# Turning and spreading the attention's row scales by transfers through DRAM

## The diff under test

For the first four tiles of each batch, `scale` now leaves gate / sum as two values per row in `row_inv`. SyncE stores the four values of each row (128 rows, 4-byte pieces) to a DRAM buffer laid out with the rows along the inside, waits for that store, and loads the result back with two transfers, each repeating a row of 128 values over 64 partitions. VectorE waits for both and multiplies y by the loaded block. TensorE's transposes and ACT's copies of these four tiles go; the fifth tile keeps the old way.

```diff
--- before.py
+++ after.py
@@ -99,12 +99,12 @@
             plan += [("qk", (m, 0))] + late_qk.get(m, [])
         for n in range(N - 2):
             plan += [("s", n)] + [("scale", n - 1)] * (n >= 1) + [("t", n - 2)] * (n >= 2)
-            plan += [("spread", n // 2 - 2)] * (n >= 4 and n % 2 == 0) + [("yhi", n // 2 - 2)] * (n >= 5 and n % 2 == 1)
+            plan += [("yhi", n // 2 - 2)] * (n >= 5 and n % 2 == 1)
             plan += [("exp", n)]
             plan += (late.get(n, []) if n == 0 else []) + BETWEEN.get(n, []) + (late.get(n, []) if n > 0 else [])
             plan += [("pv", n - 3)] * (n >= 3)
-        return plan + [("t", N - 4), ("spread", NT - 3), ("s", N - 2), ("scale", N - 3), ("exp", N - 2), ("pv", N - 5),
-                       ("t", N - 3), ("yhi", NT - 3), ("spread", NT - 2), ("pv", N - 4), ("s", N - 1), ("scale", N - 2), ("exp", N - 1)]
+        return plan + [("t", N - 4), ("s", N - 2), ("scale", N - 3), ("exp", N - 2), ("pv", N - 5),
+                       ("t", N - 3), ("yhi", NT - 3), ("pv", N - 4), ("s", N - 1), ("scale", N - 2), ("exp", N - 1)]
 
     ATTENTION = attention({}, {})
 
@@ -259,6 +259,7 @@
         sq_tile = sb("squares", [P, 512], F32)[:, :]
         row_scale = [row_scales[:, s, :, P * (NT - 1):P * NT] for s in (LO, HI)]
         scale_t, y_t = sq_tile[:, 0:2 * P], sq_tile[:, 2 * P:4 * P]
+        scales_d = nc.dram_tensor("row_scales_dram", [2, NT - 1, EP, 2, P], F32)
         pT = work[:, :].rearrange("p (r a n) -> p r a n", r=2, a=2)
         vg_tile = [staged[:, 512 * r:512 * (r + 1)] for r in range(3)]
         ln_tile = [staged[:, 1536 + 512 * r:2048 + 512 * r] for r in range(2)]
@@ -320,8 +321,8 @@
         max_ready = sem("max_ready")
         row_step = sem("row_step")
         row_scaled = sem("row_scaled")
-        spread_full = sem("spread_full")
-        spread_copied = sem("spread_copied")
+        scales_out = sem("scales_out")
+        scales_in = sem("scales_in")
         yT_lo = sem("yT_lo")
         yT_hi = sem("yT_hi")
         bn_step = sem("bn_step")
@@ -415,6 +416,21 @@
                     else:
                         sp.dma_start(out[b, P * t - PAD:P * (t + 1) - PAD, :], out_tile[t % 2]
                                      ).then_inc(stored[t % 2], 16)
+
+            def spread(b):
+
+                for t in range(NT - 1):
+                    d = scales_d[b % 2, t, :, :, :]
+                    sp.wait_ge(row_scaled, count(b, N, 2 * t + 2))
+                    sp.dma_start(d.rearrange("e a q -> q (e a)"), row_inv[:, 2 * t:2 * t + 2, :].rearrange("p e a -> p (e a)"),
+                                 allow_slow_non_contiguous=True).then_inc(scales_out, 16)
+                    sp.wait_ge(scales_out, 16 * count(b, NT - 1, t + 1))
+                    if t >= 2:
+                        u.wait_drained(sp, b, ("y", t - 2))
+                    for a in range(2):
+                        sp.dma_start(row_scale[t % 2][HD * a:HD * (a + 1), :, :],
+                                     d[:, a, :].partition_broadcast(HD)
+                                     ).then_inc(scales_in, 16)
 
             def carry(b):
 
@@ -457,6 +473,7 @@
             u.wait_full(sp, -1, ("qT", NT - 1))
             load_q_blocks(1)
 
+            spread(0)
             u.wait_full(sp, 0, ("wsgR", 0))
             sp.wait_ge(wout_lo, FC)
             load_kv(1)
@@ -470,8 +487,10 @@
                 sp.wait_ge(q_turned, DC * (i + 1))
                 load_q_blocks(i + 2)
                 store(i, (2, 3, 4))
+                spread(i + 1)
             carry(B - 2)
             store(B - 2, range(NT))
+            spread(B - 1)
             store(B - 1, range(NT))
             for r in range(2):
                 sp.wait_ge(stored[r], n_stored[r])
@@ -656,14 +675,6 @@
                         x = src(U)
                         u.wait_drained(act, part, ("y", j - 1))
                         give(nc.scalar.activation(scale_t[:, :], x[:, 2 * P:4 * P], ACT.Copy), U)
-                    elif kind == "pv" and j % 2 == 1 and j < N - 1:
-                        t = j // 2
-                        x = src(("y", t))
-                        if t > 0:
-                            u.wait_drained(act, part, ("y", t - 1))
-                        elif part > 0:
-                            u.wait_drained(act, part - 1, ("y", NT - 1))
-                        nc.scalar.activation(scale_t[:, :], x[:, 2 * P:4 * P], ACT.Copy).then_inc(spread_copied, 1)
                     elif kind == "yhi":
                         t = j
                         o = PAD if t == 0 and part % 2 else 0
@@ -782,8 +793,11 @@
                     dve.wait_ge(row_step, count(part, 2 * N, 2 * n + 1))
                     nc.vector.reciprocal(row_inv[:, n, :], row_sum[:, n, :]).then_inc(row_step, 1)
                     dve.wait_ge(row_step, count(part, 2 * N, 2 * n + 2))
-                    if t >= 2 and e == 0:
-                        dve.wait_ge(spread_full, count(part, NT - 1, t - 1))
+                    if t < NT - 1:
+                        dve.wait_ge(row_step, count(part, 2 * N, 2 * n + 2))
+                        nc.vector.tensor_tensor(row_inv[:, n, :], row_inv[:, n, :], gate[:, t, 2 * e:2 * e + 2],
+                                                ALU.mult).then_inc(row_scaled, 1)
+                        return
                     nc.vector.tensor_tensor(
                         row_scale[t % 2][:, e, :].rearrange("p (a d) -> p a d", a=2),
                         row_inv[:, n, :].rearrange("p (a d) -> p a d", d=1).to_broadcast([P, 2, HD]),
@@ -903,12 +917,14 @@
                             U = ("y", t)
                             x = src(U)[:, 0:2 * P]
                             if t < NT - 1:
-                                dve.wait_ge(spread_copied, count(part, NT - 1, t + 1))
+                                dve.wait_ge(scales_in, 32 * count(part, NT - 1, t + 1))
                             else:
                                 u.wait_drained(dve, part, ("spread", t))
                             if count(part, NT, t) > 0:
                                 dve.wait_ge(yT_lo, count(part, NT, t))
-                            give(nc.vector.tensor_tensor(y_t[:, :], x, scale_t[:, :], ALU.mult), U)
+                            give(nc.vector.tensor_tensor(
+                                y_t[:, :].rearrange("p (e n) -> p e n", e=EP), x.rearrange("p (e n) -> p e n", e=EP),
+                                row_scale[t % 2] if t < NT - 1 else scale_t.rearrange("p (e n) -> p e n", e=EP), ALU.mult), U)
                             if t == NT - 1:
                                 y_low(t)
                     elif kind == "t2":
@@ -1051,17 +1067,13 @@
                 def spread_scales(t):
 
                     pe.wait_ge(row_scaled, count(part, N, 2 * t + 2))
-                    V = ("spread", t) if t == NT - 1 else ("y", t)
-                    if t >= NT - 2:
-                        u.wait_free(pe, part, V)
+                    V = ("spread", t)
+                    u.wait_free(pe, part, V)
                     x = ps[u.slot(part, V)]
                     for e in range(EP):
                         last = nc.tensor.transpose(x[:, P * (EP + e):P * (EP + e + 1)], row_scale[t % 2][:, e, :],
                                                    ident[:, :])
-                    if t == NT - 1:
-                        finish(last, V)
-                    else:
-                        last.then_inc(spread_full, 1)
+                    finish(last, V)
 
                 for kind, j in PLAN[part]:
                     U = (kind, j)
```

## What the kernel has to compute

```python
# B, S, D, E, Hd = 8, 576, 512, 4, 64
for e in range(E):
    q = x @ wq[e]
    k = x @ wk[e]
    v = x @ wv[e]
    scores = scale * (q @ k.transpose(0, 2, 1))
    scores = np.where(causal, -1000000000.0, scores)
    scores = scores - scores.max(-1, keepdims=True)
    a = np.exp(scores)
    a /= a.sum(-1, keepdims=True) + 1e-09
    ye = a @ v @ wo[e]
    for kk in range(K):
        mask = topk[:, :, kk] == e
        out += mask[..., None] * w[:, :, kk:kk + 1] * ye
```

## Baseline

| | before |
|---|---|
| median of 3 runs | 872.27 us (870.17 to 872.38) |
| the profiled execution: time, span | 872.52 us, 870.7 us |
| PE busy | 841.0 us (97%) |
| DVE busy | 460.5 us (53%) |
| ACT busy | 403.4 us (46%) |
| POOL busy | 189.7 us (22%) |
| DMA queue q1 | 117328 packets, 46.21 MB, 21.3% of 16 engines |

### One profiled run, no edit

The page is one execution under the profiler, slowest core; times in us unless marked ns, Lnnn a source line. Parts: engine busy times, 40 slices in busy tenths (PEclk is TensorE's granted clock), DMA queues, the critical chain, the costliest instruction groups (busy, mean ns, idle before and its releaser), DMA issues.

```text
span 870.7 us, 17273 instructions
## 1 busy us (share of the span) xinstructions
PE 841.0 (97%) x6717; PEld 738.5 (85%) x6717; DVE 460.5 (53%) x1345; ACT 403.4 (46%) x979; POOL 189.7 (22%) x236
## 2 busy tenths in 40 slices
PE   6898999999999999999999999999999999999898
PEld 4586898978989798988989789897988889897796
DVE  1457655466444655466543765446554565546630
ACT  0448623475134832466324762348323673247521
POOL 1403233002330133202330032401332013310320
PEclk9889999999999999999999999999999999999999
DMA  9910345003050032300341012500304000100001
GB/s 276 232 26 2 110 110 110 13 2 107 4 115 2 1 111 51 71 2 2 110 77 38 2 54 57 122 2 2 110 25 92 1 2 2 43 25 2 2 1 61
DMA packets 117408, 47.32 MB, mean 54 GB/s; under 512 B 94352, under 2 KB 110736, under 8 KB 117328
## 3 DMA queue, kind: packets, MB, share of 16 engines
q1 hardware_dynamic: 117328, 46.21, 21.3%
HBM read 35.19 MB, written 9.44 MB: 51 GB/s over the span
## 4 chain that ended last, share of the span: by engine, by line
PE 84%; DVE 9%; ACT 2%; SPq 2%; issue 1%; DMA 1%; POOL 0%; DVEq 0%; ACTq 0%
PE w L982 35%; PE t L982 22%; PE t L1029 6%; PE w L1013 6%; PE t L1045 5%; PE t L1141 3%; PE w L1195 2%; PE t L1149 2%; DVE w L770 2%; DVE big L817 1%; PE t L1059 1%; ACT probs L637 1%; DVE work L937 1%; DVE work L945 1%; DVE work L918 1%
## 5 line engine op out<-in xcount | busy, mean ns | idle before, releaser
L982 PE MATMUL t<-big,wqk_s 128*128 128x288 f32 x768 | 111.5, 301 | 2.9 <-DVE big L875 1.7
L982 PE MATMUL w<-wout_s,big 128*128 128x512 f32 x432 | 108.1, 399 | 1.5 <-DVE big L817 0.6
L982 PEld LDWEIGHTS t<-big,wqk_s 128*128 128x128 f32 x768 | 104.4, 190 | 4.1 <-issue 2.4
L982 PE MATMUL w<-wsgT_s,big 128*128 128x288 f32 x768 | 107.6, 296 | 0.0
L982 PEld LDWEIGHTS w<-wsgT_s,big 128*128 128x128 f32 x768 | 104.2, 189 | 0.0
L637 ACT ACTIVATE probs<-w,neg_max 128x64 f32<-128x64 f32 (+4 forms) x160 | 83.1, 526 | 38.3 <-DVE neg_max L770 35.6
L982 PEld LDWEIGHTS w<-wout_s,big 128*128 128x128 f32 x432 | 79.6, 188 | 20.3 <-DVE big L817 3.2
L541 POOL TENSOR_TENSOR yT<-squares,yT 128x256 fp32r<-128x256 f32 (+1 forms) x32 | 22.4, 699 | 309.9 <-ACT yT L671 309.9
L770 DVE CUSTOM_DVE_ANT_0 w<-w,causal 128x64 f32<-128x64 f32 (+4 forms) x160 | 75.4, 513 | 19.3 <-PE w L1013 18.2
L652 ACT ACTIVATE work<-t 128x384 f32<-128x384 f32 (+3 forms) x160 | 63.5, 455 | 31.0 <-PE t L1029 29.5
L685 ACT ACTIVATE big<-work 128x576 fp32r<-128x576 f32 x32 | 22.0, 687 | 111.9 <-POOL work L560 96.3
(11 more groups left out here) (114 smaller groups left out, 1400.2 us busy)
## 6 DMA issues: line engine op xcount, KB each, us to landing
kin<-in_k_dram SPq DMA_DIRECT2D x8, 1024.0 KB, 6.2
vin<-in_v_dram SPq DMA_DIRECT2D x8, 1024.0 KB, 8.6
out_dram<-work SPq DMA_DIRECT2D x32, 256.0 KB, 2.1
qin<-in_q_dram SPq DMA_DIRECT2D x112, 72.0 KB, 2.4
staged_win<-in_moe_w_in_dram SPq DMA_DIRECT2D x4, 512.0 KB, 6.2
staged<-in_moe_w_sg_dram SPq DMA_DIRECT2D x4, 288.0 KB, 4.0
kin<-in_k_dram SPq DMA_DIRECT2D x8, 128.0 KB, 2.8
vin<-in_v_dram SPq DMA_DIRECT2D x8, 128.0 KB, 6.7
```

Source lines behind the costliest of these rows:

```text
L982: last = nc.tensor.matmul(o, stationary(hs, c), mv(hm, c), start=c == of[0] and p == 0, stop=c == of[-1] and p == len(PASSES) - 1)
```

## Timing with the edit

Slower: a run takes 22.0% more time than it did.

The kernel takes 1062.5 us (median of 4 runs, 1059.44 to 1067.52) against 872.33 us before: ratio 1.2198, 95% interval 1.2156 to 1.224. It is 190 us slower.

A forecast was written before the change was run, and what follows sets the result against it. The prediction took TensorE to bound the kernel, in the attention too. From 872.3 us it took 16 us of gross gain and added 8 us of latency, giving 864 us, range 850 to 892.

The forecast's parts named there:

- TensorE bounds the attention: Whole kernel, attention included: TensorE is the bound, busy for nearly all of each stretch.
- the two transposes per tile: L1059, four tiles per batch: the change takes two transposes per tile out of TensorE's stream.
- the 5.3 to 8.4 us between the scales and the product of y: Room in the trace before, four tiles: 6.3, 5.3, 8.4 and 5.5 us; removing work shortens these by 0.4 to 1.
- The mechanism of loss: Slow four-byte store, chain 8 us, VectorE waits in order; 36 us lost against 16 gained, near 892 us; slower 0.30.
- the landing of the store, taken as 2.8 us: Store of 512 four-byte pieces, per tile: 2.8 us, from nearest rows (128 KB of k in 2.8, stores in 2.1).
- a chain from scales to product of 5.8 us: Store, wait and two loads: 5.8 us; first and third tiles fit, second and fourth come about 1 us late.
- The loads: Two loads after the store: 0.6 us for one issue holding the queue and 2.1 us in the chain's sum.
- 16 us gained: Gross gain from TensorE's stream: about 13 us for 32 transpose pairs and about 3 us of waits for the scales.
- 8 us paid: Added latency of late tiles, partly hidden by VectorE's 0.8 us idle: about 1 us per batch, 8 us in all.
- 0.41 us for each of 32 pairs of transposes: TensorE, L1059 to L1045: next work follows the first transpose by 0.41 and 0.42 us; 32 pairs hold about 13 us.
- 3 us of waits: TensorE's waits for the scales, 5.4 us (8 times 0.7): about 3 us should be saved.

## Afterwards

### Why the prediction was wrong

**The main cause.** The store writes 512 pieces of 4 bytes side by side into 2 KB of DRAM, and its completion comes 8 to 11 us after the issue. With the same 512 pieces written 64 bytes apart (loads taking their rows from an input) the kernel took 864.11 us, and 512 bytes apart 864.68 us; side by side, with those same loads, 1029.89 us. SyncE's wait for the 32 stores was 58.2, 54.3 and 256.9 us. Nothing but the addresses that the store writes differs between these runs, each made once. In the changed kernel itself the wait was 283.1 us, 8.8 us per store, while in the store that was followed closely the DMA engines had handled all packets 0.4 us after they began.

What the memory does with such neighbours is not shown by a run. That writes into one small unit of memory have to follow one another would fit, as sixteen 4-byte pieces fall into 64 bytes here; but spacing the pieces also spread the store from 2 KB over 32 or 256 KB, and no run tells the two apart. With the same 2 KB stored as 128 neighbouring pieces of 16 bytes, four to 64 bytes, the store landed in 1.5 us and the kernel took 864.1 us, so lying side by side is not enough by itself. The Trainium skill, "DMA: Bandwidth & Descriptors", section "Specifications", says that the DMA engine does a read-modify-write below 512 bytes. If that were what costs the time here, 4-byte pieces would be slow at any spacing; the measurement decides otherwise, since at 64 and at 512 bytes apart they landed in 2.3 and 1.8 us.

**What the prediction had right.** TensorE bounds the attention, the two transposes per tile are in its stream, and what the change adds is latency that counts only beyond the 5.3 to 8.4 us between the scales and the product of y. The mechanism of loss was named too: a late store, VectorE standing in order before the next maxima. It was given too little weight and far too little size, 892 us.

**The step that failed: the landing of the store, taken as 2.8 us.** I predicted 864 us, in a range of 850 to 892, with a chain from scales to product of 5.8 us: 2.8 for the store, 0.6 for an issue, 2.1 for the loads, 0.3 for semaphores. I took the 2.8 from the nearest rows, 128 KB of k in 2.8 us and 256 KB of output in 2.1 us. None of them writes 4-byte pieces into DRAM, let alone neighbouring ones: the landing was argued from transfers of another form, and what decides here is where the pieces lie. Measured, it was 8.1 to 11.0 us on the chain that ended last. The loads were taken nearly rightly: each lands in 2.7 us without the store beside it, and the second is issued 0.6 us after the first, 3.3 us for the 2.7 that I had.

**That 864 us came out elsewhere is in part luck.** With the pieces 64 bytes apart the chain from scales to product was 5.4 to 5.8 us for the three tiles of one batch that waited, near my 5.8, and the kernel took 864.11 us, my number. But I had added it up as 16 us gained and 8 us paid. Measured, leaving the store out gained 9.6 us, and putting it back with spaced pieces cost 3.6 (864.11 for 860.54): both terms were too large, by 6.4 and 4.4 us, and the errors nearly cancel.

**What multiplied the error.** The chain is not one tile long. The next tile's store is issued behind the loads on the same queue, and loads that travel with it can complete late: the first product of one batch came 20.7 us after its scales. And in that stall, with TensorE idle since 449.35 us, its granted clock stood at 1.00 to 452.0 us and at 0.50 (1.2 GHz) after 452.4, and the matmuls that followed ran slower. Over the kernel its mean clock was 0.914 and its busy time 876.9 us; in the run without the store they were 0.994 and 831.8 us, for as many matmuls (6653), so the slower clock accounts for about 45 us. The idle time grew by 151 us, from 29.7 to 180.8, and the busy time by 36 us over the kernel before: together the 187 us between the spans.

**The gross gain was mis-sized as well.** I had 16 us: 0.41 us for each of 32 pairs of transposes, and 3 us of waits. With the store left out the kernel took 860.54 us against 870.18 us before, 9.6 us (8.9 to 12.0 by the interval). The 0.41 us from the transposes to the next product contains a gap that stays when they go. In the trace before, the transposes of the probabilities ahead of the pair began at 382.07 us and the weights of the product behind it at 382.87, 0.80 us. For the fourth tile of the batch the stretch is 394.36 to 396.27, 1.91 us:

```profile
382.07 0.66 PE L1029 MATMUL t<-ident,probs 128*128 128x128 f32 x4
...
394.36 1.09 PE L1029 MATMUL t<-ident,probs 128*128 128x128 f32 x8
...
396.27 1.09 PE L1045 MATMUL t<-work,vals 128*64 128x128 f32 x16
```

After the change the first stretch is 444.32 to 444.91, 0.59 us, and in the trace without the store the fourth is 389.24 to 390.26, 1.02 us. So a pair is worth 0.21 us, 32 pairs 6.7 us, where I had 13. The fourth tile gives 0.89 us, 0.68 more than a pair: that is the wait for the scales, which goes whole, 5.4 us in all, where I had 3. The sum is 12.1 us, and the spans of the two profiled executions differ by 12.3 (870.7 and 858.4). The 9.6 us between the medians is less, as the profiled execution of the kernel before, 872.52 us, was one of its longer ones.

### What to carry to other kernels

Before a transfer is made that turns a block by 4-byte pieces, look at the side that it writes: 512 neighbouring 4-byte pieces in DRAM took 8 us and more to complete here, the same pieces 64 bytes apart 2.3 us, and the same 2 KB in pieces of 16 bytes 1.5 us. A landing time may be borrowed from another row of a profile only if that row writes pieces of the same form to the same memory. And an instruction's worth in a bound engine is the shift of the next start when it is gone, not the distance to that start while it is there, as gaps for issue stay.

### What the runs showed of the hardware

- A store of 2 KB in 512 neighbouring 4-byte pieces kept the DMA engines busy for 0.4 us and completed 7.3 us later. Idle DMA engines in this profile did not mean that the transfer was done.
- Pieces written into SBUF landed in 2.0 us, between pieces 64 bytes apart (2.3) and 512 bytes apart (1.8) in DRAM.
- Loads followed at once by such a store landed late: up to 11.3 us instead of 2.6, and 9.2 us where they read another part of DRAM. With the store issued 3.1 us behind them (461.56 and 464.69) they did not.
- With TensorE idle from 449.35 us the granted clock was 1.00 to 452.0 and 0.50 after 452.4, and six score matmuls took 1.49 instead of 0.87 us after the stall.
